# Attention plus two feed-forward layers on one core: phi kept transposed, one guard per score tile, VectorE scaling the probabilities in SBUF, and the splits dealt out anew among the engines

**Profiler page.** One profiled execution on the slowest core, in us unless ns is written; L12 is line 12 of the kernel. 1 busy time (PEld: TensorE's weight loads), 2 busy tenths in 40 slices (PEclk: granted clock), 3 DMA queues, 4 the chain that ended last, 5 costly groups with the idle time before them and its releaser, 6 DMA issues.

```text
span 1105.2 us, 14309 instructions
## 1 busy us (share of the span) xinstructions
PE 1016.5 (92%) x5328; PEld 826.2 (75%) x5328; DVE 595.4 (54%) x940; ACT 441.5 (40%) x915; POOL 391.7 (35%) x303
## 2 busy tenths in 40 slices
PE   2766799999999996999999997899999999999998
PEld 1554577777777776788888875688888888888897
DVE  4888777877766620117999977522332232332232
ACT  3455566656666543325565554311211211121111
POOL 6434334322223105206888852222122122222222
PEclk9888899999999999999999999999999999999999
DMA  5432334444333125424434433100100010010010
GB/s 183 129 116 97 102 132 141 137 153 138 122 115 122 63 72 157 139 101 133 134 124 128 145 118 116 58 1 1 39 1 1 1 39 1 1 39 1 1 39 20
DMA packets 49124, 92.69 MB, mean 84 GB/s; under 512 B 5536, under 2 KB 13728, under 8 KB 49056
## 3 DMA queue, kind: packets, MB, share of 16 engines
q1 hardware_dynamic: 49056, 91.78, 25.2%
HBM read 68.17 MB, written 23.59 MB: 83 GB/s over the span
## 4 chain that ended last, share of the span: by engine, by line
PE 78%; DVE 11%; ACT 4%; DMA 3%; issue 2%; POOL 1%; SPq 0%; ACTq 0%
PE psum L1010 18%; PE psum L991 18%; PE psum L167 15%; PE psum L988 13%; PE psum L685 3%; DVE prob L599 3%; PE psum L675 3%; PE psum L730 2%; PE psum L737 2%; DMA w_stage<-in_w_out 2%; PE psum L668 1%; DVE low L583 1%; DVE total_eps L590 1%; DVE wb_lo L849 1%; PE psum L720 1%
## 5 line engine op out<-in xcount | busy, mean ns | idle before, releaser
L906 POOL TENSOR_TENSOR g_lo<-h_in,g_hi 128x512 fp32r<-128x512 f32 (+1 forms) x160 | 210.6, 1321 | 410.3 <-ACT g_hi L901 410.2
L901 ACT ACTIVATE g_hi<-h_in 128x512 fp32r<-128x512 f32 (+1 forms) x160 | 94.2, 589 | 392.1 <-PE psum L991 274.8
L1110 DVE TENSOR_SCALAR part<-psum,alpha_in 128x512 f32<-128x512 f32 (+1 forms) x80 | 55.8, 697 | 254.2 <-PE psum L1010 254.2
L167 PE MATMUL psum<-x_hi,wa_hi 128*128 128x512 f32 (+1 forms) x320 | 127.6, 399 | 11.3 <-ACT stage L139 11.2
L988 PE MATMUL psum<-g_hi,wb_hi 128*128 128x512 f32 (+1 forms) x320 | 120.0, 375 | 16.0 <-POOL g_lo L906 13.4
L893 DVE SCALAR_TENSOR_TENSOR part<-part 128x512 f32<-128x512 f32 (+1 forms) x80 | 84.9, 1061 | 88.2 <-ACT part L885 88.0
L421 ACT ACTIVATE prob<-psum,low 128x128 f32<-128x128 f32 (+1 forms) x144 | 79.6, 553 | 128.7 <-DVE low L583 128.7
L167 PE MATMUL psum<-x_lo,wa_hi 128*128 128x512 f32 (+1 forms) x320 | 126.8, 396 | 0.0
L167 PE MATMUL psum<-x_hi,wa_lo 128*128 128x512 f32 (+1 forms) x320 | 120.2, 376 | 0.0
L988 PE MATMUL psum<-g_hi,wb_lo 128*128 128x512 f32 (+1 forms) x320 | 118.5, 370 | 0.0
L988 PE MATMUL psum<-g_lo,wb_hi 128*128 128x512 f32 (+1 forms) x320 | 118.5, 370 | 0.0
(11 more groups left out here) (99 smaller groups left out, 1842.4 us busy)
## 6 DMA issues: line engine op xcount, KB each, us to landing
spill<-stage SPq DMA_DIRECT2D x64, 256.0 KB, 2.0
h_in<-spill SPq DMA_DIRECT2D x64, 256.0 KB, 2.6
q_raw<-in_qT SPq DMA_DIRECT2D x15, 640.0 KB, 4.2
k_raw<-in_kT SPq DMA_DIRECT2D x15, 576.0 KB, 3.6
w_stage<-in_w_out SPq DMA_DIRECT2D x32, 256.0 KB, 2.9
q_nat<-in_q_nat SPq DMA_DIRECT2D x16, 320.0 KB, 4.7
v_nat<-in_v_nat SPq DMA_DIRECT2D x16, 320.0 KB, 3.8
w_in_stage<-in_w_in SPq DMA_DIRECT2D x16, 256.0 KB, 2.8
```

Source lines behind the costliest of these rows:

```text
L167: mm = pe.matmul(hid1(n), w[:, f, c * P:c * P + P], x[:, c, at:at + t], start=step == 0, stop=step == STEPS - 1)
L901: act.activation(g_hi[:, n % G_RING, 0:t], h_in[:, n % H_RING, 0:t], ACT.Copy).then_inc(s_ghi, 1)
L906: pool.tensor_tensor(g_lo[:, n % G_RING, 0:t], h_in[:, n % H_RING, 0:t], g_hi[:, n % G_RING, 0:t].bitcast(F32), ALU.subtract).then_inc(s_g ...
L1110: dve.tensor_scalar(part[:, n % 2, 0:t], hid2(n), 0.0, alpha_in[:, f:f + 1], ALU.min, ALU.mult)\
```

**Old kernel.**

- time, median of 3 (lowest to highest): 1106.29 us (1105.6 to 1106.59)
- the profiled execution's own time; its span: 1107.04 us; 1105.2 us
- busy: PE, DVE, ACT, POOL: 1016.5, 595.4, 441.5, 391.7 us
- chain of waits by engine: PE 78%, DVE 11%, ACT 4%, DMA 3%
- same place on that chain in successive early pairs: 50.40, 75.34, 99.55, 123.86 us
- in successive late pairs: 244.93, 268.27, 291.62, 314.97 us
- first and last piece of `project` of layer 1 on that chain: start 495.19 us; end 708.26 us
- DVE reciprocal of 128x1, 128x3, 128x10: 164, 176, 217 ns
- PE: four phi transposes of a pair, all pairs; memory matmul, 384 columns: 10.1 us; 13.6 us

**Reference program.**

```python
def _attn_ref(q, k, v, M_prev, z_prev, beta):          # B, H, S, D = 4, 8, 576, 64
    scores = scale * np.matmul(q, k.transpose(0, 1, 3, 2))
    scores = np.where(causal, -1e9, scores)
    a = np.exp(scores - scores.max(-1, keepdims=True))
    a /= a.sum(-1, keepdims=True) + 1e-09
    local = np.matmul(a, v)
    q_p = np.where(q > 0, q, np.exp(q) - 1.0) + 1.0     # phi
    mem_out = (q_p @ M_prev) / (q_p @ z_prev[..., None] + 1e-06)
    g = sigmoid(beta)                                   # one value per head
    return g * mem_out + (1 - g) * local

x = attention as (2304, 512)
h = x @ w_in;  x = where(h >= 1, h, where(h <= -1, 0, (h + 1) ** 2 / 4)) @ w_out     # d_ff = 2048
h = x @ w_in2; out = (max(h, 0) + alpha * min(h, 0)) @ w_out2
```

**Modification.**

- phi is made from a transposed load of q, so that its five transposes fall away. The norm is a matmul with z spread over the rows; ACT adds the small constant, DVE takes the reciprocal of 128x576, POOL multiplies phi by it. The gate goes into M.
- Each score tile has its own sum, guard and reciprocal; the scaling is a `tensor_scalar` with two columns in place of a two-tensor operation.
- The splits of k and q move to POOL; the blocks are fed in the order 0, 1, 2, 3, 4 and projected as 0, 4, 1, 2, 3.
- In layer 1's activation DVE clips, ACT squares, DVE takes the larger; the rest of g (both layers) moves from POOL to DVE. Weight splits that DVE did go to POOL and partly into layer 2.

```diff
-ORDER = [0, 1, 2, 4, 3]
-ORDER2 = [4, 0, 1, 2, 3]
+ORDER = [0, 1, 2, 3, 4]
+ORDER2 = [0, 4, 1, 2, 3]
...
+                def times_recip(p):
+                    pool.wait_ge(s_recip, p + 1)
+                    pool.tensor_tensor(phi[p % 2][:], phi[p % 2][:], norm[:], ALU.mult).then_inc(s_phin, 1)
+
+                def split_k(p):
+                    pool.wait_ge(s_k, 16 * p)
+                    pool.tensor_scalar(k_raw[:], k_raw[:], 1.0 / D ** 0.5, 1.0, ALU.mult, ALU.mult).then_inc(s_ks, 1)
+                    pool.wait_ge(s_ks, p)
+                    after(pool, s_score, NT * (p - 1))
+                    pool.tensor_copy(k_hi[p % 2][:], k_raw[:]).then_inc(s_khi, 1)
                     pool.wait_ge(s_khi, p + 2)
-                    after(pool, s_score, NT * (p - 1))
                     pool.tensor_tensor(k_lo[p % 2][:], k_raw[:], k_hi[p % 2][:].bitcast(F32), ALU.subtract)\
                         .then_inc(s_klo, 1)
...
+                def rest_of_q(p):
+                    pool.wait_ge(s_qhi, p + 2)
+                    pool.wait_ge(s_phin, p)
+                    pool.tensor_tensor(q_hl[p % 2][D:P], q_raw[D:P], q_hl[p % 2][D:P].bitcast(F32), ALU.subtract)\
+                        .then_inc(s_qlo, 1)
...
+                def invert_norm(p):
+                    dve.wait_ge(s_turn_sb, USE["tail", p] + 1)
+                    dve.reciprocal(norm[:], norm[:]).then_inc(s_recip, 1)
...
-                    dve.scalar_tensor_tensor(total_eps[:, t], total[:, t], 1e-9, total[:, t], ALU.add, ALU.max)\
-                       .then_inc(s_inv, 1)
+                    dve.tensor_scalar(total_eps[:, i:i + 1], total[:, i:i + 1], 1e-9, None, ALU.add).then_inc(s_inv, 1)
                     dve.wait_ge(s_inv, at + 1)
-                    dve.reciprocal(total_inv[:, t], total_eps[:, t]).then_inc(s_inv, 1)
+                    dve.reciprocal(total_inv[:, i:i + 1], total_eps[:, i:i + 1]).then_inc(s_inv, 1)
                     dve.wait_ge(s_inv, at + 2)
-                    for i in tiles:
...
-                        dve.scalar_tensor_tensor(prob_tile(i), prob_tile(i), total_inv[:, i:i + 1],
-                                                 column.to_broadcast([P, KEYS[i]]),
-                                                 ALU.mult, ALU.mult).then_inc(s_scaled, 1)
+                    dve.tensor_scalar(prob_tile(i), prob_tile(i), total_inv[:, i:i + 1], column,
+                                      ALU.mult, ALU.mult).then_inc(s_scaled, 1)
...
+                def norm_main(p):
...
+                    pe.matmul(turn(use)[:], mz[p % 2][:, 1], phi[p % 2][:, 0:MAIN], start=True, stop=True)\
+                      .then_inc(s_turn, 1)
...
-            def half_up(act, n):
+            def clip(dve, n):
                 t = size2(n)
-                act.wait_ge(s_hload[n % H_RING], 16 * (n // H_RING + 1))
-                after(act, s_g, n - 1)
-                act.activation(part[:, n % 2, 0:t], h_in[:, n % H_RING, 0:t], ACT.Relu,
-                               bias=half_col[:, 0:1], scale=0.5).then_inc(s_part, 1)
-
-            def activate(dve, n):
+                dve.wait_ge(s_hload[n % H_RING], 16 * (n // H_RING + 1))
+                after(dve, s_g, n - 1)
+                dve.tensor_scalar(part[:, n % 2, 0:t], h_in[:, n % H_RING, 0:t], -1.0, 1.0, ALU.max, ALU.min)\
+                   .then_inc(s_part, 1)
+
+            def square(act, n):
+                u = part[:, n % 2, 0:size2(n)]
+                act.wait_ge(s_part, n + 1)
+                act.activation(u, u, ACT.Square, bias=half_col[:, 0:1], scale=0.5).then_inc(s_square, 1)
+
+            def larger(dve, n):
                 t = size2(n)
-                u = part[:, n % 2, 0:t]
                 g = h_in[:, n % H_RING, 0:t]
-                dve.wait_ge(s_part, n + 1)
-                dve.scalar_tensor_tensor(u, u, 1.0, u, ALU.min, ALU.mult).then_inc(s_square, 1)
                 dve.wait_ge(s_square, n + 1)
-                dve.scalar_tensor_tensor(g, g, 0.0, u, ALU.max, ALU.max).then_inc(s_g, 1)
+                dve.tensor_tensor(g, g, part[:, n % 2, 0:t], ALU.max).then_inc(s_g, 1)
...
-            def rest_of_g(pool, n):
+            def rest_of_g(dve, n):
                 t = g_size(n)
-                pool.wait_ge(s_ghi, n + 1)
-                pool.tensor_tensor(g_lo[:, n % G_RING, 0:t], h_in[:, n % H_RING, 0:t],
+                dve.wait_ge(s_ghi, n + 1)
+                dve.tensor_tensor(g_lo[:, n % G_RING, 0:t], h_in[:, n % H_RING, 0:t],
                                    g_hi[:, n % G_RING, 0:t].bitcast(F32), ALU.subtract).then_inc(s_glo, 1)
...
                 for n in range(EARLY, NH):
                     k, f = divmod(n, FT)
                     if n + 1 < NH:
-                        half_up(act, n + 1)
+                        square(act, n + 1)
                     round_g(act, n)
...
-                for n in range(NH):
+                for n in range(EARLY):
+                    clip(dve, n)
+                    larger(dve, n)
+                    rest_of_g(dve, n)
+                clip(dve, EARLY)
+                for n in range(EARLY, NH):
                     k, f = divmod(n, FT)
-                    activate(dve, n)
+                    larger(dve, n)
+                    if n + 1 < NH:
+                        clip(dve, n + 1)
+                    rest_of_g(dve, n)
                     if k == BLOCKS - 1 and f in (8, 9, 10, 11):
                         rest_of_x2(dve, 0, f - 8)
-                    if n >= NH - FT + 2:
-                        split_b_lo_dve(dve, n - (NH - FT + 2) + FT)
-                split_b_lo_dve(dve, 2 * FT - 2)
-                split_b_lo_dve(dve, 2 * FT - 1)
```

More of the change, by code:

```diff
@@ L180, in fused_kernel @@
             k_lo = [sb(f"k_lo{i}", [P, 2, S], F32R) for i in range(2)]
[L181 to L184, removed]
+            q_pair = sb("q_pair", [P, S])
+            expneg = sb("expneg", [P, S])
+            phi = [sb(f"phi{i}", [P, S]) for i in range(2)]
+            norm = sb("norm", [P, S])
             v_nat = [sb(f"v_nat{i}", [P, KT, 2, D]) for i in range(2)]
-            m_diag = [sb(f"m_diag{i}", [P, P]) for i in range(2)]
-            z_row = sb("z_row", [P, 2, D])
-            phiT = [sb(f"phiT{i}", [P, S]) for i in range(2)]
+            mz = [sb(f"mz{i}", [P, 2, P]) for i in range(2)]
             prob = sb("prob", [P, PROB_AT[NT]])
@@ L201, in fused_kernel @@
             total_inv = sb("total_inv", [P, 32])
[L202 to L205, removed]
+            eps_col = sb("eps_col", [P, 32])
             beta_in = sb("beta_in", [P, 32])
@@ L294, in attend_sync @@
                     sp.dma_start(q_raw[:, a], qT_in[0, :, a]).then_inc(s_first_q[a], 16)
-                load_q_nat(0)
+                load_q_pair(0)
                 sp.dma_start(beta_in[:, 0:H], beta.partition_broadcast(P)).then_inc(s_beta, 16)
-                load_z(0)
+                load_vm(0)
                 load_k(1)
                 load_q(1)
[L300 to L303, removed]
+                load_q_pair(1)
+                load_k(2)
+                load_q(2)
+                load_q_pair(2)
+                for p in range(PAIRS):
+                    first, last = chunks(p)
                     if live(p + 1):
@@ L307, in attend_sync @@
                         spill_h(sp, 4 * (p - 4) - 1)
+                    for f in range(first, (first + last) // 2):
+                        load_w(f)
                     if p >= 4:
                         spill_h(sp, 4 * (p - 4))
-                    if live(p + 2):
-                        load_z(p + 2)
+                    if live(p + 3):
+                        load_k(p + 3)
                     if p >= 4:
                         spill_h(sp, 4 * (p - 4) + 1)
[L314 to L318, removed]
+                    for f in range((first + last) // 2, last):
+                        load_w(f)
                     if p >= 4:
@@ L381, in split_w @@
                                        ALU.subtract).then_inc(s_wlo, 1)
-                for p in range(-2, PAIRS):
-                    if live(p + 1):
[L385 to L391, removed]
-                        negatives(p + 2)
[L393 to L396, removed]
+                rest_of_first_k(0)
+                rest_of_first_k(1)
+                negatives(0)
+                for p in range(-1, PAIRS):
+                    first, last = chunks(p)
+                    if live(p + 1):
+                        gate_m(p + 1)
+                    if live(p + 2):
+                        negatives(p + 2)
+                        split_k(p + 2)
+                    for f in range(first, (first + last) // 2):
+                        split_w(f)
+                    if live(p + 1):
+                        times_recip(p + 1)
+                    for f in range((first + last) // 2, last):
+                        split_w(f)
+                    if live(p + 2):
+                        if last:
+                            pool.wait_ge(s_wlo, last)
```

(175 more changed lines are left out.)

149 lines of the change are left out of this document (51 added, 98 removed).

**Estimate beforehand.** No engine was taken as full in the first four pairs, PE in later ones, a DVE-ACT ring in layer 1's projection. Terms -9 - 11 + 29 = +9 gave a little over 1114, taken as 1112 us, between 1086 and 1134.

**Outcome.** Run time went up by 2.9%.

The changed kernel takes 1137.88 us (median of 4, 1134.14 to 1142.88) beside 1106.44 us: a ratio of 1.0286, 95% interval 1.0235 to 1.0337. It is slower by 31 us; the two profiled executions, whose spans are 1105.2 and 1132.8 us, differ by 27.6 us. That difference divides into four stages, cut at the same work in both kernels: attention up to its last matmul, feeding of the two blocks left, projection of layer 1 from its first matmul on, layer 2.

The account below looks back on a forecast made before the run.

Parts of the forecast that it names:

- -9 for attention: Attention: 12 us gained in the early four pairs, 4 us given back over twelve later ones, less gains; net -9.
- -11 for feeding the two blocks left after attention: Feeding: the full block, fed while weights are split, hides the copies that PE waited for; -11 us.
- +29 for layer 1's projection: Layer 1's projection: 242 us in place of 213, from full tiles, short tiles and POOL's weight splits.
- nothing for layer 2: Layer 2: DVE has slack for the rest of g, so the time stays.
- 0.5 us each for the norm's matmul: Attention's later pairs: the norm's matmul costs PE about 0.5 us more than the transposes.
- DVE's new reciprocal: Attention: a reciprocal of 128x576 on DVE, about 6 ns a column, an estimated 3.5 us.
- a ring with no slack: Layer 1's projection: DVE's and ACT's orders form a ring, with hand-overs 3.1 us a tile against 2.72.
- tiles put at 3.1 us (full) and 2.0 us (short): Layer 1's projection: 64 full tiles take 198 us, 16 short ones 32 us.
- 22 weight splits put at 12 us: Layer 1's projection: POOL's weight splits beside DVE add up to 1 us each, say 12 us.
- The 213 us that it took off: Layer 1's projection before the change: its time, with 13.4 us of waits for POOL's rest.
- the forecast's 12: Attention's first four pairs, where no engine is full: 3 us a pair gained, 12 us.
- The rival for attention: Attention, a follow-up theory absent from the forecast: POOL's splits of q and k make DVE late; no chance given.

**Why the prediction was wrong in size and right in direction.**

The forecast was 1112 us, between 1086 and 1134, and slower; the kernel takes 1137.88 us, where the one before took 1106.44. Its sum was -9 for attention, -11 for feeding the two blocks left after attention, +29 for layer 1's projection, nothing for layer 2: 1115, of which it made 1112. Measured between the same instructions in the two profiled executions are +15.1, -10.4, +22.8 and +0.1. The step that failed is attention, by 24 us: its later pairs were charged 0.5 us each for the norm's matmul, and DVE's new reciprocal was put at nothing there because PE is full in the trace of before.

- **Main cause of the slower time: the order of DVE's and ACT's work in layer 1's projection (+22.8 us).** The forecast had this mechanism right: clip, square, larger, round and rest hand over to each other in a ring with no slack. Exchanging two calls on ACT, so that it rounds a tile before it squares the next, let the square run beside the rest of g: the stage fell from 242.2 to 197.5 us with PE full, and the kernel to 1092.4 us, below the 1106.4 of before. Cutting POOL's splits of layer 2's weights to 32 columns brought the stage only to 223 us (one execution). So about 20 of the 45 us above a full PE are POOL's hold-ups and the rest is the ring, but both are paid only because the ring has no slack.
- **The projection's size was met partly by luck.** The forecast's 242 us for the stage is what it took, by two errors that cancel: tiles put at 3.1 us (full) and 2.0 us (short) take 2.95 and 1.85, about 12 us less in all, and 22 weight splits put at 12 us cost about 20. The 213 us that it took off are the stage of before without its first three tiles; with them that stage is 219.4 us, so that +29 was 6 us too much.
- **The miss: the reciprocal in attention (+15.1 where -9 was forecast).** The forecast knew its length (3.5 us estimated, 3.74 measured, 60 us in all) but weighed it only in the first pairs. That an engine is full in the trace of before does not say what will end last when another, in the same order of work, gets 3.7 us more in one piece. The stretch of reciprocal, phi and maximum stands on DVE ahead of an exponential that PE needs before a pair's last score tile; PE had done the filling work queued ahead of that and waited 37.2 us in all. With the reciprocal over 32 columns this wait was 6.6 us, attention ended 27.6 us earlier, and a late pair took 23.9 in place of 25.5 us; that is about 0.5 us above the 23.35 of before, which fits the 0.5 us for the matmul. That run also freed the phi that follows (0.75 in place of 1.98 us in late pairs), and the two shares were not parted. Before pair 3 the change was ahead by 12.6 us, as the forecast's 12 has it, but by luck: 9.5 of these were won ahead of pair 0, by what is not known, and only 1 us a pair from there on in place of 3. Then pairs 3 to 8 lost 13.6 us and pairs 8 to 15 lost 13.7.
- **Pairs 3 to 8** have a second load: POOL splits layer 1's weights between the product with the reciprocal and the rest of q, and PE waits for q. With the small reciprocal these five pairs still took 127.2 us beside 121.7 before (135.2 in the changed kernel). That this POOL chain costs the difference is not shown: with the splits of q and k put back to ACT and DVE, PE no longer waited for q in these pairs, and they took 140.3 us.
- **The rival for attention, POOL's hold-up of DVE's scaling**, is in the trace (131.4 us of scaling in place of 93.4, although the new form takes 0.55 us for 512 columns when alone and the old 0.75). But with the small reciprocal the scaling still took 124.9 us while attention fell by 27.6; and putting the splits of q and k back to ACT and DVE brought the scaling down to 102.3 us and made the kernel 10.6 us slower; the 1.49 us that DVE got for it joined the same stretch.
- **Feeding: right.** That the full block, fed while the weights are loaded, hides the copies was priced at 11 us; the stage fell from 81.8 to 71.4 us. The old order put back alone brought it to 82.1 us. PE's wait for the copies itself fell by 7.4 us (11.2 to 3.8); the other 3 us were not traced.
- **Layer 2** had the slack for the rest of g on DVE that the forecast gave it: 396.9 and 397.0 us.
- **The range** ended 22 us above the forecast. It was laid around the projection's term and held nothing for later pairs in which DVE, not PE, ends last. The direction hung on little: with -9 for attention the other stages, as measured, leave the kernel 3.5 us slower.

**What to carry to other kernels.**

When an elementwise chain passes to and fro between two in-order engines, add up the round trip from one tile to the next, and compare that, not the busy time of either engine, with the pace of the engine they feed; exchanging two calls on one of them took the stage here from 242 to 197 us. Before counting work as free because another engine is full, look for the stretch in which it stands in its queue, and what it delays there. Cut a stage at the same instruction in both kernels: here three early tiles were worth 6 us. Work moved to GpSimd is not free for VectorE: look at which VectorE operations it will meet.

**What the runs showed of the hardware.**

DVE's operations on two tensors in SBUF and its wide `tensor_scalar` from SBUF to SBUF did not slow down beside a POOL operation but stood until it ended. The scaling of 384 columns issued at 253.43 us, which takes 0.48 us when nothing holds it, ended at 255.53, 0.2 us after POOL's rest of q (252.07 + 3.25 = 255.32). Reductions from PSUM (0.68 us) and the `tensor_scalar` of one column (135 to 155 ns in all 144) kept their time. The Trainium skill, "SBUF — State Buffer", section "SBUF: two separate sides", says that VectorE and GpSimd share one pair of ports that is an exclusive lock for the whole instruction, taken by VectorE's two-input operations and its two-port modes. The trace agrees, with 1.78 us beside a weight split and 0.68 without for the same two-input operation. The new scaling is faster alone, but POOL was busy for 200.5 us of attention in place of 134.0, and in sum the scaling took 131.4 us in place of 93.4.

The reciprocal costs 3.743 us for 128x576 and 0.344 us for 128x32, 6.2 ns a column, where a two-tensor operation of 512 columns takes 0.69 us, 1.3 ns a column.
